# Forming the second tree level token-major for one batch of each pair, with ScalarE multiplying v by head

### What is the reference?

```python
for t in range(S):                       # attention, state per batch and head
    cur = outer(u * k[t], v[t])
    y[t] = r[t] @ (state + cur)
    state = w[t][:, None] * state + outer(k[t], v[t])
xn = y / sqrt(mean(y*y) + 1e-6) * rms_g  # then two feed-forward layers
x1 = (silu(xn @ w_gate) * (xn @ w_val)) @ w_out
out = max(x1 @ w1, x1 @ w2, x1 @ w3) @ w_out2
```

### What does the change do?

From the third tile on (a >= 2), for batch j = 0 of each pair, level 1 is no longer scored. The pairs of tokens at distances 1, 2 and 3 within blocks of four are formed as level 0 is: r times shifted k, scaled by one or two w, summed by head, times shifted v. The distance 1 pairs ride in the neighbour term, through further rows of k_prev and v_prev; distances 2 and 3 have loads of their own (five into x1s, one into prod). For all tiles, the products of v and the sums move from one VectorE instruction to eight on ScalarE, one a head. x1s now serves as buffer, so the first layer's results are held in xn, stored a pass at a time. The second layer's first loads into xn come five parts later.

```diff
+def far(a, j=0):
+    return a >= FAR_FIRST and j == 0           # FAR_FIRST = 2
+FAR_SCALED_AT = (3, 7)
 def scores(a, duo, level, j):                  # TensorE
-    if level == 0:
+    lowest = 2 if far(a, j) else 1
+    if level < lowest:
         return
+def scaled_by_act(a):
+    return True
+def scale_heads(out, values, sums):            # ScalarE
+    for hd in range(H):
+        last = nc.scalar.activation(out[:, hd, :], values[:, hd, :], ACT.Copy, scale=sums[:, hd:hd + 1])
+    return last
 def duo_steps(a, duo, slot):                   # ScalarE
             slot(2 * level + j)
+            if 2 * level + j in FAR_SCALED_AT:
+                scale_far(a, duo, 2 + FAR_SCALED_AT.index(2 * level + j))
+        if level in NEIGHBOURS_AT:
+            scale_neighbours(a, duo, NEIGHBOURS_AT.index(level))
     if first_duo(a, duo):
+        scale_own(a, duo, 0)
+        scale_own(a, duo, 1)
         squares(a, duo, 0)
...
 def own_term(a, duo, j):                       # VectorE
-    times_sums(prod[j][:, :, :], vL[j][:, :, :], diag[:, j, :]).then_inc(v_used, 1)
+    if not scaled_by_act(a):
+        times_sums(prod[j][:, :, :], vL[j][:, :, :], diag[:, j, :]).then_inc(v_used, 1)
+def far_step(a, duo, i):                       # VectorE
+    if i in (0, 4):
+        tt(prod_prev[:, :, :], rL[0][:, :, :], k_far, ALU.mult).then_inc(far_prod, 1)
+    elif i in (1, 5):
+        nc.vector.tensor_reduce(diag_prev[:, :], prod_prev[:, :, :], axis=AX.X, op=ALU.add).then_inc(far_summed, 1)
+    elif i == 7:
+        tt(xn_heads(b), xn_heads(b), prod_prev[:, :, :], ALU.add).then_inc(far_added, 1)
+def scale_far_k2(a, duo, j):                   # GpSimd, after level 0
+    after(pool, far_w_in, a - FAR_FIRST, 48 * DUOS, 48 * (duo + 1))
+    after(pool, far_k2_in, a - FAR_FIRST, 16 * DUOS, 16 * (duo + 1))
+    tt(far_k2, far_k2, far_w, ALU.mult).then_inc(far_k_scaled, 1)
+def scale_far_k3(a, duo, j):                   # GpSimd, after level 2
+    tt(far_w2, far_w2, far_w, ALU.mult).then_inc(far_w_joined, 1)
+    tt(prod[j][:, :, :], prod[j][:, :, :], far_w2, ALU.mult).then_inc(far_k_scaled, 1)
 def load_duo(waits, duo, a):                   # SP, behind v and v_prev of both batches
+    if far(a):
+        load_far_w(b0, a)                      # three loads
+        load_far_k2(b0, a)
+        load_far_v(b0, a, 2)
+        load_far_k3(b0, a)
```

More of the change, by code:

```diff
@@ L43, with rwkv_moe_kernel @@
 PAD = 64
-def rwkv_moe_kernel(nc, rc, kc, wc, r, k, v, u, g_w1, v_w1, o_w1, rms_g, w1, w2, w3, o_w2, out):
+def rwkv_moe_kernel(nc, rc, kc, wc, r, k, v, w, u, g_w1, v_w1, o_w1, rms_g, w1, w2, w3, o_w2, out):
     B, TILES, _, _, PAIRS, _ = rc.shape
@@ L162, in rwkv_moe_kernel @@
         rkp_done = sem("rkp_done")
+        k_prev2_in = sem("k_prev2_in")
+        v_prev2_in = sem("v_prev2_in")
+        prev_added = sem("prev_added")
+        far_zeroed = sem("far_zeroed")
+        far_w_in = sem("far_w_in")
+        far_k2_in = sem("far_k2_in")
+        far_k3_in = sem("far_k3_in")
+        far_v_in = sem("far_v_in")
+        far_w_joined = sem("far_w_joined")
+        far_k_scaled = sem("far_k_scaled")
+        far_prod = sem("far_prod")
+        far_summed = sem("far_summed")
+        far_term = sem("far_term")
+        far_added = sem("far_added")
         prev_term = sem("prev_term")
@@ L240, in first_tile, with far_nth @@
             return isinstance(a, int) and a == 0
+        def far(a, j=0):
+            return a >= FAR_FIRST and j == 0
+        def far_nth(duo, distance):
+            return 2 * duo + distance - 1
         def last_tile(a):
@@ L309, in rwkv_moe_kernel @@
         x1s2 = x1s[:, :, :].rearrange("p a n -> p (a n)")
+        far_w, far_w2, far_k2, far_v = [x1s2[:, i * DM:(i + 1) * DM].rearrange("p (h d) -> p h d", d=D) for i in range(4)]
+        FAR_ROWS = (slice(2, P), slice(3, P))
         stage = [x1s2[:, 0:PIECE], x1s2[:, PIECE:2 * PIECE],
@@ L348, in rwkv_moe_kernel @@
         NEIGHBOURS_AT = (4, 5)
+        FAR_SLOT = 2
+        FAR_SCALED_AT = (3, 7)
+        FAR_FIRST = 2
         TAIL_AT = 2 * LEVELS
@@ L393, in load_waits @@
                 waits = [[(a - 1) * B + b + 1, a * B + b - 1, a * B + b] for b in range(B)]
-                if not isinstance(a, int):
-                    waits = [[sp.snap(n) for n in ns] for ns in waits]
                 return waits
@@ L413, in load_rk_tokens @@
                 after(sp, rkp_done, free)
+                if far(a, b % 2):
+                    after(sp, far_prod, a - FAR_FIRST, B, b)
                 load(rL, r)
@@ L428, in load_k_prev, with every_fourth, load_second_rows, load_far_w @@
                 sp.dma_start(k_prev[1:P:2, :, :], even_tokens(k, b, a)).then_inc(k_prev_in, 16)
+                if far(a, b % 2):
+                    load_second_rows(k_prev, k, b, a, k_prev2_in)
+            def every_fourth(src, b, a, first):
+                return src[b, bass.ds(a * T, T), :, :].rearrange("(n four) h d -> four n h d", four=4)[first]
+            def load_second_rows(dst, src, b, a, loaded):
+                sp.dma_start(dst[2:P:4, :, :], every_fourth(src, b, a, 1)).then_inc(loaded, 16)
+            def load_far_w(b, a):
+                sp.wait_ge(far_zeroed, 1)
+                after(sp, far_k_scaled, a - FAR_FIRST, B, b)
+                sp.dma_start(far_w[2:P:4, :, :], every_fourth(w, b, a, 1)).then_inc(far_w_in, 16)
+                sp.dma_start(far_w[3:P:4, :, :], every_fourth(w, b, a, 2)).then_inc(far_w_in, 16)
+                sp.dma_start(far_w2[3:P:4, :, :], every_fourth(w, b, a, 1)).then_inc(far_w_in, 16)
+            def load_far(dst, src, b, a, distance, loaded):
+                sp.dma_start(dst[distance:P, :, :], src[b, a * T:(a + 1) * T - distance, :, :]).then_inc(loaded, 16)
+            def load_far_k2(b, a):
+                after(sp, far_prod, a - FAR_FIRST, B, b - 1)
+                load_far(far_k2, k, b, a, 2, far_k2_in)
+            def load_far_k3(b, a):
+                after(sp, own_added, a, B, b - 1)
+                load_far(prod[b % 2], k, b, a, 3, far_k3_in)
+            def load_far_v(b, a, distance):
+                after(sp, far_term, a - FAR_FIRST, B, far_nth(b // 2, distance) - 1)
+                load_far(far_v, v, b, a, distance, far_v_in)
             def load_duo(waits, duo, a):
@@ L448, in load_duo, with store_pass @@
                     load_v_prev(b, a)
-                load_k_prev(batches[1], a, waits[batches[1]][2])
-            def store_x1(m, copied):
-                after(sp, x1_copied, copied)
-                sp.dma_start(x1_dram[m], x1s[:, :, :]).then_inc(x1_stored, 16)
+                    if far(a, b % 2):
+                        load_second_rows(v_prev[b % 2], v, b, a, v_prev2_in)
+                if far(a):
+                    b0, b1 = batches
+                    load_far_w(b0, a)
+                    load_far_k2(b0, a)
+                    load_far_v(b0, a, 2)
+                    load_far_k3(b0, a)
+                if duo == 0 and not first_tile(a):
+                    store_pass(a - 1)
+                if far(a):
+                    load_far_v(b0, a, 3)
+                load_k_prev(batches[1], a, waits[batches[1]][2])
+            def store_pass(n):
+                after(sp, x1_copied, n + 1, KC)
+                toks = tokens(n)[0]
+                held = x1s if n == PASSES - 1 else xf
+                sp.dma_start(x1_dram[max(n - 1, 0)][:, :, toks], held[:, :, toks]).then_inc(x1_stored, 16)
             for b in range(2):
@@ L470, in _ @@
             load_duo(load_waits(0), 1, 0)
[L471 to L484, removed]
+            for a in range(1, TILES):
+                for duo in range(DUOS):
+                    load_duo(load_waits(a), duo, a)
+            store_pass(PASSES - 2)
             sp.wait_ge(wt2_lo, XN_FREE)
-            sp.wait_ge(x1_stored, 16 * (TILES - 1))
+            sp.wait_ge(x1_stored, 16 * (PASSES - 1))
             sp.dma_start(xf[:, :, :], x1_dram[0]).then_inc(xf_in, 16)
-            store_x1(TILES - 1, PASSES * KC)
-            sp.wait_ge(x1_stored, 16 * TILES)
+            store_pass(PASSES - 1)
+            sp.wait_ge(x1_stored, 16 * PASSES)
             def phase2_load(i):
@@ L529, in scores @@
                 after(pe, k_scaled, a, STEPS, k_nth(a, duo, level - 1, j))
-                if level == 1 and duo and last_tile(a):
+                if level == lowest and duo and last_tile(a):
                     after(pe, top_taken, a, B, 2 * (duo - 1) + j + 1)
-                elif level == 1:
+                elif level == lowest:
                     after(pe, u_taken, a, B, 2 * duo + j - 1)
@@ L542, in scores @@
                               start=True, stop=True)
-                last.then_inc(scores_done, 1)
+                last.then_inc(scores_done, 2 if level == 1 and far(a) else 1)
             def attended(a, duo, j):
@@ L846, in take_wide_scores, with scale_neighbours, scale_far, scale_own @@
                                          ACT.Copy).then_inc(wide_taken, 1)
```

(150 more changed lines are left out.)

### What does the profiler show before the change?

How to read it: one execution, slowest core, us unless ns; L and a number is a source line. 1 busy time by engine, 2 the same in 40 slices (tenths; PEclk the granted TensorE clock), 3 DMA queues, 4 the chain that set the end, 5 groups by cost and what they waited for, 6 DMA issues and landing times.

```text
span 1000.7 us, 15536 instructions
## 1 busy us (share of the span) xinstructions
PE 984.6 (98%) x5636; PEld 853.8 (85%) x5636; DVE 544.6 (54%) x873; ACT 295.2 (29%) x587; POOL 410.2 (41%) x410
## 2 busy tenths in 40 slices
PE   8899999999999999999999999999999999999998
PEld 5799999988888888888888888888888888888887
DVE  6886889766757677666757566233331212222221
ACT  3534233332241413332241314333321212121211
POOL 8554567464535565464545554222121111111111
PEclk9999999999999999999999999999999999999999
DMA  7624032131120303031120400312201010101000
GB/s 225 216 85 143 21 108 82 47 104 54 53 76 28 119 13 108 20 103 56 50 78 24 135 1 5 95 64 80 79 12 52 21 42 21 42 21 42 25 6 32
DMA packets 35360, 64.75 MB, mean 65 GB/s; under 512 B 4832, under 2 KB 19552, under 8 KB 35296
## 3 DMA queue, kind: packets, MB, share of 16 engines
q1 hardware_dynamic: 29104, 51.59, 16.1%
q10 hardware_dynamic: 6192, 12.32, 4.1%
HBM read 54.46 MB, written 9.44 MB: 64 GB/s over the span
## 4 chain that ended last, share of the span: by engine, by line
PE 92%; DVE 3%; DMA 2%; POOL 1%; issue 1%; ACT 1%; SPq 0%; DVEq 0%; ACTq 0%; POOLq 0%
PE ps_gv L520 12%; PE ps_gv L522 12%; PE ps_gv L521 12%; PE ps_sc L541 11%; PE ps_acc L520 8%; PE ps_acc L522 8%; PE ps_acc L521 8%; PE ps_desk L567 4%; PE ps_sc L522 3%; PE ps_sc L521 3%; PE ps_sc L520 3%; PE ps_desk L562 2%; PE ps_sc L592 1%; PE ps_desk L521 1%; PE ps_desk L522 1%
## 5 line engine op out<-in xcount | busy, mean ns | idle before, releaser
L1339 POOL TENSOR_TENSOR kT<-kT,wT 128x256 f32<-128x256 f32 x164 | 170.9, 1042 | 143.9 <-PE ps_sc L541 109.6
L541 PEld LDWEIGHTS ps_sc<-rB,kT 128*96 128x96 f32 (+4 forms) x1152 | 141.6, 176 | 17.3 <-DVE rB L1084 4.2
L541 PE MATMUL ps_sc<-rB,kT 128*96 128x128 f32 (+4 forms) x1152 | 149.6, 273 | 5.4 <-DVE A L1108 1.9
L1438 POOL TENSOR_TENSOR h_lo<-h2f,h_hi 128x512 fp32r<-128x512 f32 x36 | 46.2, 1284 | 246.0 <-ACT h_hi L1032 246.0
L1312 POOL TENSOR_TENSOR h_lo<-act_h,h_hi 128x512 fp32r<-128x512 f32 (+1 forms) x83 | 103.5, 1247 | 100.5 <-ACT h_hi L818 97.9
L1084 DVE TENSOR_TENSOR rB<-rB,wT 128x512 f32<-128x512 f32 x144 | 117.4, 823 | 43.4 <-PE ps_sc L541 39.5
L1056 DVE TENSOR_TENSOR act_h<-act_h,ps_gv 128x512 f32<-128x512 f32 (+1 forms) x84 | 51.2, 610 | 114.2 <-PE ps_gv L522 112.1
L814 ACT ACTIVATE act_h<-ps_gv 128x512 f32<-128x512 f32 (+1 forms) x84 | 45.0, 536 | 189.4 <-PE ps_gv L522 188.7
L520 PE MATMUL ps_acc<-h_hi,wo_hi 128*128 128x512 f32 (+1 forms) x252 | 96.0, 381 | 1.6 <-POOL h_lo L1312 1.4
L520 PE MATMUL ps_gv<-x_hi,wg_hi 128*128 128x512 f32 (+1 forms) x252 | 95.9, 380 | 1.3 <-DVE x_lo L1200 1.3
L520 PE MATMUL ps_gv<-x_hi,wv_hi 128*128 128x512 f32 (+1 forms) x252 | 95.6, 380 | 0.5 <-DVE act_h L1056 0.5
(11 more groups left out here) (160 smaller groups left out, 1911.3 us busy)
## 6 DMA issues: line engine op xcount, KB each, us to landing
kT<-in_k_channels SPq DMA_DIRECT2D x24, 256.0 KB, 3.7
wT<-in_w_channels SPq DMA_DIRECT2D x24, 256.0 KB, 4.1
rB<-in_r_channels SPq DMA_DIRECT2D x44, 128.0 KB, 2.7
kL<-in_k_tokens SPq DMA_DIRECT2D x24, 192.0 KB, 2.4
rL<-in_r_tokens SPq DMA_DIRECT2D x24, 192.0 KB, 2.5
vL<-in_v_tokens SPq DMA_DIRECT2D x24, 192.0 KB, 2.4
x_scratch<-x1s SPq DMA_DIRECT2D x6, 768.0 KB, 4.0
xn<-x_scratch SPq DMA_DIRECT2D x6, 768.0 KB, 4.3
```

Of the source, the lines that this page charges most:

```text
L541: last = mm(ps_sc[lefts, j, q * T:(q + 1) * T], kT[2 * duo + j][:, q, lefts], rights, start=True, stop=True)
L1339: tt(half(kT[b][:, :, :], h, 0), half(kT[b][:, :, :], h, 0), block_decay(b, h, 1), ALU.mult).then_inc(k_scaled, 1)
L1438: tt(h2_lo[:, f, :], h2f[:, f % 2, :], h2_hi[:, f, :].bitcast(F32), ALU.subtract).then_inc(h2_lo_done, 1)
```

### What were the times without the change?

| | before |
|---|---|
| median of 3 runs | 1002.23 us (1002.2 to 1002.49) |
| the profiled execution | 1002.52 us, its span 1000.7 us |
| TensorE busy | 984.6 us (98%) |
| VectorE, GpSimd, ScalarE busy | 544.6, 410.2, 295.2 us |
| chain that ended last | PE 92%, DVE 3%, DMA 2% |
| a token-major load of k, issue to landing | 2.4 us, median |

### What was expected?

TensorE was taken to bound the kernel where work is removed: 1002.2 - 8.4 (dropped score groups) + 3.5 (start) + 0.5 (new stalls) = 997.8 us, range 994.5 to 1002. Chances: 0.73 faster, 0.14 the same, 0.13 slower.

### Faster or slower?

New time over old: 1.0111, so slower.

The changed kernel takes 1013.21 us (median of 4 runs, 1012.17 to 1014.59), beside 1002.22 for the kernel before: a ratio of 1.0111, 95% interval 1.0093 to 1.0128. It is 11 us slower; 997.8 was forecast, with a range of 994.5 to 1002.

What follows compares the result with a forecast made beforehand.

Steps and rivals of the forecast that it cites:

- TensorE sets the pace where scores are dropped: Third to sixth tile: TensorE is busy throughout, so eight dropped level 1 score groups at 1.05 us gain 8.4 us.
- The start pays: Before layer one: additions wait for three ScalarE blocks, 6.0 us in place of about 2.1, partly hidden; 3.5 us lost.
- The chain that I had counted: Program start: second neighbour's block and both own terms' blocks, one behind the other on ScalarE before the additions, 6.0 us.
- Its blocks of 2 us delay nothing that TensorE needs within the next two parts: Later tiles: ScalarE gets some 12 us a pair where it idles for two thirds, without delaying TensorE.
- Small new stalls later: Allowance for new stalls after the move of work to ScalarE: 0.5 us lost.
- The way to a slower kernel that I named: GpSimd waits for far-term loads before rescaling k; 1.5 us late in eight pairs loses 12 us, 1009 us; slower: chance 0.13.
- Eight instructions for one: ScalarE blocks: about 250 ns for 48 columns, so eight take 2.0 us where VectorE needed 0.72.

### Why was the prediction wrong?

**The main cause.** The kernel became 11 us slower (1013.2 beside 1002.2; 997.8 was forecast) because multiplying v by head on ScalarE costs more in the first two tiles, of which the forecast counted only the start, than the dropped scores give in the four later ones. A block of eight instructions took 1.9 us where VectorE needed one of 0.72. In the trace the start of the program, the rest of the first tile and the second tile became 6.1, 2.9 and 5.3 us longer, while the four later tiles gave 4.3 us. With the products put back on VectorE in the first two tiles alone, the kernel took 1000.8 us in place of 1013.2 and was 0.27% faster than before; with them on VectorE in all tiles, but for those of distances 2 and 3, it took 997.7. With the blocks cut to one instruction of 0.61 us at the same places, which leaves out seven of the eight sums, it took 1001.2: most of what they cost is their length. In the trace of that run 5.6 of the 14.3 us stay.

**TensorE sets the pace where scores are dropped: right, the size a little off.** I took a group's duration for its worth (1.07 us in the trace, 1.05 in my sum). The pitch is what counts, from the scores' start to the next part: 1.73 us with two groups, 0.81 with one, so 0.92 each and 7.4 us for eight, not 8.4.

**The start pays: right, too small.** The additions that layer one waits for stand behind three blocks on ScalarE, and I counted 3.5 us for it; it was 6.1. The chain that I had counted came out at 3.1: the last own term was added at 38.35 us beside 35.23. Two things were missing. The second neighbour's block also stands in front of the copies of the last scores, so TensorE waited 1.6 us for them. And as that wait ended its granted clock fell to half, 1.2 GHz, for 10.2 us; the products with v took 3.63 us instead of 1.88 and held the last addition, 4.4 us late. What made the clock fall isn't shown: with one instruction a block that wait was 0.3 us, and the clock still fell, 3 us after it, for 3.4 us. With idle products put into that stretch the mean clock from 33 to 46 us rose from 0.61 to 0.74 and layer one began 1.4 us earlier, of which 0.3 us are chance; that execution ran at half the clock again later, so what the clock costs in the total stays open.

**"Its blocks of 2 us delay nothing that TensorE needs within the next two parts": this step failed.** I read the slack in a stretch of the third and fourth tile, where ScalarE idles for two thirds and a part of layer one takes 2.16 us, and used it for all tiles. In the first two tiles a part covers 256 tokens instead of 512 and takes 1.16 us in the second tile; two parts are then hardly longer than one block. In the rest of the first tile TensorE's waits for GpSimd, which works behind ScalarE's splits, grew from 1.4 to 4.3 us. In the second ScalarE's blocks met the copies of the scores and, at the tile's end, stood in one chain with the squares and the normalisation that the next tile waits for: 8.2 us lost in a stretch to which my sum gave nothing. With the products back on VectorE in these tiles, 5.8 of them were gone; 2.4 stayed, which was not explained. I had looked at the change by where the new terms are, and the move to ScalarE acts in every tile. The span grew by 10.0 us where 4.4 less was forecast: of the 14.4 us between, 8.2 belong to this step, 2.6 each to the start and to the stalls below, 1.0 to the worth of a group.

**Small new stalls later: 0.5 us allowed, 3.1 lost.** Of 7.4 us the four later tiles gave 4.3; in the fourth tile TensorE waits 0.37 us for a copy of scores that stands behind a block, and each of the other three has such a wait too. One instruction a block brought 6.3 us of the 7.4, VectorE (for all but distances 2 and 3) 5.1.

**The way to a slower kernel that I named took place, and cost little.** GpSimd, I wrote, might wait for the loads of the far terms (five by my count; the trace has seven a pair) before it rescales k, and TensorE's scores with it, for 12 us. In the changed kernel GpSimd did wait for them, in seven of the eight pairs, 17.7 us in all and 4.0 at the longest. But TensorE hardly felt it: in the fourth tile GpSimd waited 2.99 us and the scores that follow started without a wait, and the four tiles with these loads became shorter.

**Eight instructions for one.** I estimated about 250 ns for each from an instruction of one column and one of 384; the trace shows 319, and 1.9 us a block against my 2.0. That the block came out right is luck: the instructions were longer than I thought, and they overlap, following one another every 0.23 us. The Trainium skill, "ScalarE: Activation LUTs", section "What ACT_TABLE_LOAD costs", gives 186 ns and 0.833 ns a column, 93 ns more for each scale or bias that is read from a column of 128 values, and an overlap of 93 ns between instructions that follow one another. From that page of the Trainium skill 48 columns with such a scale are estimated at 319 ns and eight in a row at 1.9 us; the trace agrees with both. The same page of the Trainium skill, section "Rules for kernel authors", sends multiplications to VectorE. The run with the products of distances 0 and 1 there in all tiles, 997.7 against 1013.2 us, agrees. The reason that the Trainium skill gives there is speed per element in bf16, which no run here shows: these products are float32.

### What carries over to other kernels?

Slack read in one stage holds for that stage: before work moves to an idle engine, list every stage in which it moves and compare the block's length with the shortest part that must hide it. A per-head scale makes one instruction into eight, and the eight cost more than their columns: 1.9 us here, where one instruction over the same 384 columns took 0.61. Put such blocks only where the parts are long, and not in front of a copy that TensorE waits for. The worth of dropped matmuls is the pitch to the next one (0.92 us here), not their duration (1.07).

### What did the runs show of the hardware?

A wait of 1 to 2 us on TensorE can be followed by a loss of clock, and need not be. In the changed kernel 10.2 us at a granted clock of 0.5 followed the first pair's wait; with the products of v on VectorE in the first two tiles, a wait of 1.75 us at the first tile's end was followed by 3.4 us at 0.5. But the length of one wait does not decide it: at the first tile's end the changed kernel waited 2.06 us and the clock stayed at 1.0, while with the added idle products it waited 2.05 us there and 3.4 us at 0.5 followed. Executions of the kernel with these products on VectorE in the first two tiles fall apart by the clock: the three with a mean clock of 1.0 took 998.25 to 999.07 us, the seven with 0.998 took 1000.68 to 1001.55. The kernel before shows both too, so differences of 2 us between kernels here should be read with the clock beside them.
